# Scores of later tiles in the first network's resting bank of two, masks ahead of a branch, and queries loaded ahead of keys

## What was changed

`take_bank` now gives the scores the up bank that isn't being written, when the up ring has two banks, the step that reads that bank has already been put in the list, and the place lies from 2 up to, but not including, 7 places behind the start of the present up block. Otherwise the scores keep bank 2, as turned columns always do. Two lags of sink steps change, and one of `low_g`. At the start VectorE makes its masks ahead of its branch (`general.vector()`) rather than behind it, the second part of job 0's low query moves behind the first `neg`, job 1's cuts come due half a place earlier, and the loads of jobs 1 and 2 issue queries ahead of keys.

```diff
-              copy_sinks=5.3, weigh_sinks=9.5, ...
-              cut_sinks=-3.2, low_sinks=5.7, ...
+              copy_sinks=4.3, weigh_sinks=9.5, ...
+              cut_sinks=-3.2, low_sinks=6.1, ...
...
+RESTS_FROM, RESTS_UNTIL = 2, 7
...
-PLACES_1 = dict(combine=0, high_g=3.6, low_g=6)
+PLACES_1 = dict(combine=0, high_g=3.6, low_g=5)
@@ take_bank
         b = banks[n % len(banks)]
+        if ring == "S" and len(self.layout.get("up", [])) == 2:
+            resting = self.layout["up"][(self.turn["up"] + 1) % 2]
+            if self.reader.get(resting, None) in self.placed and self.up_from + RESTS_FROM <= self.place < self.up_from + RESTS_UNTIL:
+                b = resting
         self.bank[step] = b
@@ attention
-                begin = at + (2 * pace if j == 0 else 0)
+                begin = at + (1.5 * pace if j == 0 else 0)
@@ up
         if first == 0:
+            self.up_from = self.place
@@ vector
             low_q(0, 0)
-            general.vector()
             own.wait_ge("s_const", 3)
             vec.tensor_scalar(bias2[:, :, SINKS:], ...)
             ...
             vec.tensor_tensor(bias0[:], ...).then_inc(sem["s_mask"], 1)
-            low_q(0, 1)
+            general.vector()
...
                                              accum_out=nmax[:, j % 2, n:n + 1]).then_inc(sem["s_neg"], 1)
+                    if u == 0:
+                        low_q(0, 1)
@@ sync
             for j in range(1, RAWS):
+                load_q(syn, j)
                 load_k(j)
-                load_q(syn, j)
```

More of the change, by code:

```diff
@@ L29 @@
 BESIDE = dict(sum=2, scores=0, neg=-0.1, exp=1, high_q=-2.3, high_k=-1.5, low_q=-1.65, low_k=0.55, load=6.2, gather=2, turn_sinks=5.8,
-              copy_sinks=5.3, weigh_sinks=9.5, turn=5.2, copy=4.3, weigh=7.2, norm=10.2, turn_x=10.1, high_x=9.8, low_x=10.7, values=10.6, sinks=9.9,
-              cut_sinks=-3.2, low_sinks=5.7, overlay=0.3, inverse=5.8, turn_inverse=7.3, spread=5.4, copy_inverse=7.6)
+              copy_sinks=4.3, weigh_sinks=9.5, turn=5.2, copy=4.3, weigh=7.2, norm=10.2, turn_x=10.1, high_x=9.8, low_x=10.7, values=10.6, sinks=9.9,
+              cut_sinks=-3.2, low_sinks=6.1, overlay=0.3, inverse=5.8, turn_inverse=7.3, spread=5.4, copy_inverse=7.6)
 FIRST_STAGES, FIRST_CUTS = (8, 10, 12), (17, 21, 25, 29, 33)
 CUT_BESIDE, CUT_AFTER = 3, 2
+RESTS_FROM, RESTS_UNTIL = 2, 7
 PACES = dict(tile1=3.5, tile2=3.5)
```

## The computation

```python
def attention(q, k, v, n_sink, window):        # 2 x 8 heads, 768 positions, head size 64
    scores = (q @ k.T) / sqrt(64)
    keep = (key < n_sink) | ((0 <= query - key) & (query - key < window))   # 4 and 128
    return softmax(where(keep, scores, -1e9)) @ v

x = tokens_by_features(attention)              # 1536 x 512
h = x @ w_in                                   # 512 -> 2048
g = where(h >= 1, h, where(h <= -1, 0, (h + 1) ** 2 / 4))
x = g @ w_mid                                  # 2048 -> 512
gate, val = sigmoid(x @ w_gate), x @ w_val     # 512 -> 1536 each
out = (gate * val) @ w_out                     # 1536 -> 512, float32
```

## Where the time went without the edit

| | us |
|---|---|
| median of 3 runs (lowest, highest) | 686.08 (683.3, 687.48) |
| time of the profiled execution / its span | 686.09 / 684.3 |
| TensorE busy (matmuls) | 662.1, 97% |
| VectorE busy | 259.0, 38% |
| ScalarE busy | 312.8, 46% |
| GpSimd busy | 291.2, 43% |
| mean granted TensorE clock | 0.997 |

### Profiler output for the unedited kernel

How to read it: one execution, slowest core, us unless ns; L and a number is a source line. 1 busy time by engine, 2 the same in 40 slices (tenths; PEclk the granted TensorE clock), 3 DMA queues, 4 the chain that set the end, 5 groups by cost and what they waited for, 6 DMA issues and landing times.

```text
span 684.3 us, 9246 instructions
## 1 busy us (share of the span) xinstructions
PE 662.1 (97%) x3164; PEld 527.0 (77%) x3165; DVE 259.0 (38%) x558; ACT 312.8 (46%) x747; POOL 291.2 (43%) x282
## 2 busy tenths in 40 slices
PE   7998999998999999999999999999999999999998
PEld 4876777766677777788877888888888888888886
DVE  5656355463565655544434231111211111211111
ACT  6777567666656776554555531122311122311122
POOL 6777467564656677464776720003310022300021
PEclk9999999999999999999999999999999999999999
DMA  4754143351422332233554520002320002400001
GB/s 133 196 156 133 50 129 106 102 156 48 131 67 73 99 110 63 77 112 90 160 152 132 146 57 0 1 0 62 108 62 1 0 17 61 137 18 0 1 31 62
DMA packets 68768, 55.44 MB, mean 81 GB/s; under 512 B 5041, under 2 KB 57649, under 8 KB 68721
## 3 DMA queue, kind: packets, MB, share of 16 engines
q1 hardware_dynamic: 68032, 54.45, 27.8%
q10 hardware_dynamic: 688, 0.39, 0.2%
HBM read 55.35 MB, written 3.15 MB: 85 GB/s over the span
## 4 chain that ended last, share of the span: by engine, by line
PE 83%; ACT 3%; DMA 3%; DVE 3%; issue 3%; SPq 2%; POOL 2%; DVEq 0%; ACTq 0%
PE bank L679 25%; PE bank L681 24%; PE bank L680 24%; PE bank L702 2%; PE bank L668 2%; PE bank L717 2%; DMA weight_stage<-in_w_val 1%; PE bank L703 1%; SPq L1253 1%; PE bank L737 1%; POOL weight_low_early L1237 1%; POOL weight_low_late L1237 1%; DMA weight_stage<-in_w_in 1%; PE bank L776 1%; ACT weight_high_early L1122 1%
## 5 line engine op out<-in xcount | busy, mean ns | idle before, releaser
L1237 POOL TENSOR_TENSOR weight_low_early<-weight_stage,weight_high_early 128x512 fp32r<-128x512 f32 x122 | 161.7, 1333 | 307.1 <-ACT weight_high_early L1122 304.9
L963 DVE TENSOR_TENSOR g_full<-bank,half_activated 128x512 f32<-128x512 f32 x84 | 57.8, 688 | 235.6 <-PE bank L681 191.8
L679 PE MATMUL bank<-x_high,weight_high_early 128*128 128x512 f32 x324 | 130.8, 404 | 0.9 <-POOL weight_low_early L1237 0.9
L681 PE MATMUL bank<-x_high,weight_low_early 128*128 128x512 f32 x324 | 126.8, 391 | 0.0
L680 PE MATMUL bank<-x_low,weight_high_early 128*128 128x512 f32 x324 | 126.4, 390 | 0.0
L1140 ACT CAST g_high<-g_full 128x512 fp32r<-128x512 f32 x84 | 52.0, 619 | 104.6 <-DVE g_full L963 104.6
L1122 ACT CAST weight_high_early<-weight_stage 128x512 fp32r<-128x512 f32 x117 | 70.5, 616 | 44.0 <-PE bank L681 17.9
L968 DVE TENSOR_TENSOR g_low<-g_full,g_high 128x512 fp32r<-128x512 f32 x84 | 68.5, 816 | 50.0 <-ACT g_high L1140 50.0
L679 PE MATMUL bank<-g_high,weight_high_early 128*128 128x512 f32 x192 | 78.8, 410 | 0.0
L681 PE MATMUL bank<-g_high,weight_low_early 128*128 128x512 f32 x192 | 75.3, 392 | 0.0
L680 PE MATMUL bank<-g_low,weight_high_early 128*128 128x512 f32 x192 | 75.0, 391 | 0.0
(11 more groups left out here) (113 smaller groups left out, 1028.1 us busy)
## 6 DMA issues: line engine op xcount, KB each, us to landing
weight_stage<-in_w_mid SPq DMA_DIRECT2D x42, 256.0 KB, 2.7
weight_stage<-in_w_in SPq DMA_DIRECT2D x40, 256.0 KB, 2.9
weight_stage<-in_w_out SPq DMA_DIRECT2D x22, 256.0 KB, 2.7
k_raw<-in_kT SPq DMA_DIRECT2D x48, 99.0 KB, 2.6
weight_stage<-in_w_gate SPq DMA_DIRECT2D x18, 256.0 KB, 2.9
weight_stage<-in_w_val SPq DMA_DIRECT2D x18, 256.0 KB, 2.9
out<-out_stage SPq DMA_DIRECT2D x12, 256.0 KB, 2.2
q_raw<-in_qT SPq DMA_DIRECT2D x32, 64.0 KB, 2.4
```

The costliest lines, as they stand in the source:

```text
L679: ten.matmul(dst, lhs[0], rhs[0], start=first, stop=False)
L681: return ten.matmul(dst, lhs[1], rhs[0], start=False, stop=last)
L963: vec.tensor_tensor(gfull[:, i, :], bk[:, :], half[:, i, :], ALU.max if net == 0 else ALU.mult).then_inc(sem["s_full"], 1)
L1237: gps.tensor_tensor(slot_low[slot], wstage[:, n % STAGES, :], slot_high[slot].bitcast(F32), ALU.subtract).then_inc(sem["s_weight_low"], 1)
```

## Measured

The edit saved 0.99% of the run time.

The changed kernel takes 677.56 us (median of 5 runs, 676.64 to 680.73) against 683.49 us (median of 5, 683.3 to 687.48), a ratio of 0.9901 with a 95% interval of 0.9873 to 0.9928. The profiled execution took 680.73 us, the slowest of the five, with a span of 679.0 us; its granted clock was 0.67 from 20 to 25 us and 0.66 from 65 to 70 us, against a mean of 1.0 over the whole of three of the others. By the lists of steps the order of TensorE's work is the same, and 37 of the 64 woven scores go to bank 0 or 1.

The account below looks back on a forecast made before the run. TensorE was taken to bound the kernel, busy for 662.1 of 684.3 us. From 686.1 us, less 6 us of bank 2 waits, plus 1 us for a new wait, came 681.1 us; predicted 681.0 us, range 676.5 to 685.5 us.

Parts of the forecast that it names:

- four rows of waits at the shared bank: Woven part, bank 2: scores wait for probability copies (4.7 and 0.9 us) and sink columns (2.3); turned probabilities for score reads (2.3).
- How much of them goes: Woven part: about 60% of the scores move to the resting bank, taking about 6 us of 10.2 us.
- What comes back as a new wait: Woven part: the next up block must wait until the moved scores are read out; 1 us allowed.
- The strongest way to the other side: VectorE reads about 38 moved scores late, each holding an up block 0.57 us: 702 us; slower by over 1%: 0.05.
- The start, priced at nothing: Start: first scores read about 0.8 us earlier, but the chain runs through queued loads up to a query; counted 0.
- What is saved is kept: Behind the woven part: TensorE has no pause to hide the gain (50.00 of 50.00 busy), and weights are cut in step.

## Afterwards

### Why the prediction was right

The forecast was 681.0 us (676.5 to 685.5) from a start of 686.1 us, a gain of about 5 us. Measured were 677.56 us and 683.49 us, a gain of 5.9 us (ratio 0.9901, 0.9873 to 0.9928). Of the 3.4 us between forecast and measured time, 2.6 us are the starting point: 686.08 us was the median of three runs, and the same kernel with two more runs has 683.49 us.

**The main cause.** In the woven part one PSUM bank took the scores and the turned probabilities in turn, and TensorE waited at it. Moving 37 of 64 scores to the up bank that isn't being written gives 5.7 of the 6.1 us that the whole change brings at full clock: the move alone took 677.51 us, the kernel before 683.22 us, the whole change 677.1 us, with the order of TensorE's work the same in both. That it is the waits and not the banks is shown by putting them back with the banks left as changed. With TensorE waiting before each moved score until bank 2 is free, the kernel took 681.49 us, 4.4 us more. With the turns waiting until the moved scores have been read, it took 679.85 us, of which 1.0 to 1.3 us is the wait and 1.4 us one long pause with a clock dip behind it, an estimate from start times.

The Trainium skill, PSUM — Partial Sum Buffer, section "Summary: rules for kernel authors", says that while PSUM is being read the matmuls should target a different bank, guarded by bank with semaphores. The trace agrees on what the different bank is worth: TensorE's waits at the shared bank, which are such guards, fell from 10.2 to 4.7 us. No run here goes without the guard.

**Which pauses the change acts on: right.** The prediction took four rows of waits at the shared bank, 10.2 us, out of 22 us of all pauses. These four shrank, by 5.5 us.

**How much of them goes: right in size, in part by luck.** It priced all four rows alike, at 60%, from five places in eight; 58% of the scores moved (37 of 64), and the waits shrank by 54%. What a wait was worth had little to do with its length. Scores behind the turned sink columns, a row of 2.3 us, gave 3.2 of the 5.95 us that the move alone gains in the woven part, as five of the seven moved. The longest single wait for turned probabilities, 1.57 us, gave 0.1 us: VectorE was late there by 1.42 us, on a wait for ScalarE, and other waits on VectorE took its place. The end of tile 1, where no network matmul covers the chain of turn, copy, scores and `neg` through the bank, gave 1.6 us.

**What comes back as a new wait: the reason was wrong.** The prediction allowed 1 us for up blocks that wait until moved scores are read. None did. What the move brought was the reverse: one moved score waited 0.5 us for `combine` to read the resting up bank, which cost 0.6 us. The strongest way to the other side, 702 us by 38 late reads of the moved scores, rested on the wait that never appeared.

**Short holds, not priced.** The list of waits undercounts. TensorE's idle time between 50 and 280 us was 10.97 us before and 8.22 us with the move alone, 2.75 us less, while the work there finished 5.95 us sooner. The rest sits in time that counts as busy: a scores matmul behind a hold takes 0.36 to 0.39 us and one that follows without a pause 0.28 us. The times that the scores' weight load was held by a reader of the shared bank fell from 15 to 6, and its idle times with no releaser shown from 22 to 11. So a gain that was summed from listed pauses met a measured gain of about the same size that came in good part from elsewhere.

**The start, priced at nothing: right.** Everything but the move took 684.45 us against 685.19 us, ratio 0.9990 (0.9967 to 1.0013), and 0.5 us less at full clock, which can't be told from zero. The first transposes of tile 0 began at 21.58 us with these edits and at 21.74 us without them.

**What is saved is kept: nearly.** The prediction said that no pause behind the woven part hides it. The lead shrank by 0.3 us there, where TensorE now waits 1.3 us for cut weights instead of 0.9 us.

**The clock, missed.** The kernel before ran with a mean granted clock of 0.998 or less in 9 of 15 runs and the kernel with everything but the move in 7 of 10, against none of 4 with the move alone and 2 of 5 with the whole change. It doesn't carry the 6.1 us, which compares runs at full clock, but it moves medians by a us or two. That the move makes dips rarer is not shown: with the scores' wait put back, and most of the pauses with it, all 6 runs had a mean clock of 0.999 or more, and with the turns' wait put back all 4 had 0.997.

### What to carry to other kernels

Where one buffer is handed back and forth between two kinds of work of a bound engine, look for a buffer that rests in the same period, and take the waits at the shared one times the share of uses that move as a rough size of the gain; then put each wait back by itself to see which one paid. Don't rank single waits by their length. A long one is worth little where the engine that ends it is late for another reason (1.57 us gave 0.1 us here), and a short one that also holds a weight load is worth more than its pause (0.24 us gave 0.5 us). Both are seen by comparing the start times of the same instruction in both traces.

### What the runs showed of the hardware

The granted clock fell to half for a while although TensorE had made only short pauses. With everything but the move, the profiled execution took 687.08 us, and its clock by stretches of 5 us at the end of tile 1 was (length, TensorE busy, clock, DMA):

```profile
155.00:160.00 5.00, 3.25 (x15) 0.93 0.20 54
160.00:165.00 5.00, 3.96 (x19) 0.50 0.34 96
165.00:170.00 5.00, 5.00 (x14) 0.55 0.04 12
```

No pause there was over 0.8 us, but several came one after the other, among small matmuls and transposes. Nearly the same pauses (0.21, 0.45, 0.62 and 0.46 us) stand in the profile of the kernel before from 159 to 162 us, and there the clock stayed at 1.00 from 155 to 170 us. So these pauses can come ahead of a fall and don't always bring one. In the kernel with the turns' wait put back, the profiled run's clock fell at the end of a single pause of 2.44 us, and all four of its runs had a mean clock of 0.997. While the clock was at half, matmuls of the down products started every 0.43 us and not every 0.23 us:

```profile
166.28 0.63 PE L688 MATMUL bank<-g_low,weight_high_early 128*128 128x512 f32 x1
166.70 0.63 PE L689 MATMUL bank<-g_high,weight_low_early 128*128 128x512 f32 x1
...
170.31 0.39 PE L687 MATMUL bank<-g_high,weight_high_early 128*128 128x512 f32 x1
170.54 0.39 PE L688 MATMUL bank<-g_low,weight_high_early 128*128 128x512 f32 x1
```

The three stretches lack 5.1 us of clock (5 us times 0.07, 0.50 and 0.45); the same kernel at full clock took 682.71 us, 4.4 us less. By the Trainium skill, TensorE: Matmul & The Clock Gate, section "What's actually happening", the gate has two levels, 1.2 and 2.4 GHz. The trace agrees: the granted clock is 0.50 or 1.00 while the 0.43 or 0.23 us are measured, times that differ by a factor of 1.9. The dips don't come in every run of one kernel, so a difference of some us between medians of a few runs can be theirs alone, and the mean clock of each run tells.
